# Attention with 6-bit buckets ahead of two feed-forward stages: key bits by full-height matmuls, reciprocals by transposes, values in two groups

**Profile.** How to read it: one execution, slowest core, us unless ns; L and a number is a source line. 1 busy time by engine, 2 the same in 40 slices (tenths; PEclk the granted TensorE clock), 3 DMA queues, 4 the chain that set the end, 5 groups by cost and what they waited for, 6 DMA issues and landing times.

```text
span 1604.8 us, 17875 instructions
## 1 busy us (share of the span) xinstructions
PE 1582.7 (99%) x7409; PEld 1279.9 (80%) x7409; DVE 461.4 (29%) x812; ACT 459.2 (29%) x750; POOL 386.7 (24%) x193
## 2 busy tenths in 40 slices
PE   8999999999999999999999999999999999999999
PEld 6776667788888878888888888888888888888887
DVE  6777775111111223221121211211112112112121
ACT  5666655544444411211121121121121112112110
POOL 4454353444444400210120040031021012004000
PEclk8999999999999999999999999999999999999999
DMA  4222220432322300110120020020011002001000
GB/s 151 65 84 80 69 73 1 158 99 92 105 92 94 104 0 1 54 52 0 32 74 0 12 94 0 1 79 27 1 53 53 0 28 77 0 7 47 27 27 27
DMA packets 26400, 81.89 MB, mean 51 GB/s; under 512 B 3152, under 2 KB 5328, under 8 KB 26320
## 3 DMA queue, kind: packets, MB, share of 16 engines
q1 hardware_dynamic: 26320, 80.76, 15.4%
HBM read 74.85 MB, written 3.15 MB: 49 GB/s over the span
## 4 chain that ended last, share of the span: by engine, by line
PE 81%; DVE 0%; ACT 0%; DMA 0%; issue 0%; DVEq 0%
PE wide_ps L543 13%; PE wide_ps L545 13%; PE wide_ps L544 13%; PE ps L768 11%; PE ps L770 11%; PE ps L769 11%; PE ps L697 3%; PE ps L698 3%; PE ps L699 3%; DMA staged<-slices 0%; DVE out_sb L970 0%; PE wide_ps L734 0%; PE wide_ps L733 0%; PE wide_ps L756 0%; ACT L886 0%; ACT w_hi_late L818 0%
## 5 line engine op out<-in xcount | busy, mean ns | idle before, releaser
L846 ACT ACTIVATE g_hi<-wide_ps 128x512 fp32r<-128x512 f32 x192 | 114.8, 598 | 870.8 <-PE wide_ps L545 870.8
L943 DVE SCALAR_TENSOR_TENSOR g_lo<-wide_ps,g_hi 128x512 fp32r<-128x512 f32 x192 | 132.8, 692 | 778.5 <-ACT g_hi L846 778.5
L656 POOL TENSOR_TENSOR w_lo_early<-staged,w_hi_early 128x1024 fp32r<-128x1024 f32 x52 | 124.4, 2392 | 773.7 <-ACT w_hi_early L818 773.7
L543 PE MATMUL wide_ps<-x_hi,w_hi_early 128*128 128x512 f32 x480 | 188.3, 392 | 3.9 <-DVE g_lo L921 3.5
L545 PE MATMUL wide_ps<-x_hi,w_lo_early 128*128 128x512 f32 x480 | 187.7, 391 | 0.0
L544 PE MATMUL wide_ps<-x_lo,w_hi_early 128*128 128x512 f32 x480 | 187.7, 391 | 0.0
L543 PE MATMUL wide_ps<-x_hi,w_hi_late 128*128 128x512 f32 x480 | 186.8, 389 | 0.0
L545 PE MATMUL wide_ps<-x_hi,w_lo_late 128*128 128x512 f32 x480 | 186.7, 389 | 0.0
L544 PE MATMUL wide_ps<-x_lo,w_hi_late 128*128 128x512 f32 x480 | 186.7, 389 | 0.0
L656 POOL TENSOR_TENSOR w_lo_late<-staged,w_hi_late 128x1024 fp32r<-128x1024 f32 x56 | 133.6, 2393 | 162.8 <-ACT w_hi_late L818 162.8
L768 PE MATMUL ps<-w_hi_late,g_hi 128*128 128x512 f32 x384 | 149.9, 390 | 0.0
(11 more groups left out here) (122 smaller groups left out, 2205.7 us busy)
## 6 DMA issues: line engine op xcount, KB each, us to landing
staged<-slices SPq DMA_DIRECT2D x108, 512.0 KB, 3.5
q_raw<-q_t SPq DMA_DIRECT2D x16, 384.0 KB, 3.1
k_raw<-k_t SPq DMA_DIRECT2D x16, 384.0 KB, 4.4
v_sb<-v_p SPq DMA_DIRECT2D x16, 192.0 KB, 2.5
out<-out_sb SPq DMA_DIRECT2D x12, 256.0 KB, 2.0
q_mask<-q_st SPq DMA_DIRECT2D x14, 192.0 KB, 2.9
w_raw<-slices SPq DMA_DIRECT2D x4, 512.0 KB, 6.4
gate_raw<-w_gate SPq DMA_DIRECT2D x1, 256.0 KB, 6.7
```

Source lines behind the costliest of these rows:

```text
L543: pe.matmul(dst, w_hi[:, cols], shared.x_hi[:, c, xs], start=(c == 0), stop=False)
L656: pool.tensor_tensor(w_lo[u % 8], staged[:, u % 4, :], as_f32(w_hi[u % 8]), ALU.subtract)\
L846: act.activation(g_hi[:, j % 4, :], hid[j % 2][:, :], ACT.Relu).then_inc(expert_hi, 1)
L943: dve.scalar_tensor_tensor(out=g_lo[:, j % 4, :], in0=hid[j % 2][:, :], scalar=0.0, in1=as_f32(g_hi[:, j % 4, :]), op0=ALU.max, op1=ALU.su ...
```

**Old kernel.**

| | before |
|---|---|
| median of the runs | 1606.31 us |
| profiled execution, own time | 1606.63 us |
| its span | 1604.8 us |
| PE busy | 1582.7 us (99%) |
| DVE busy | 461.4 us (29%) |
| ACT busy | 459.2 us (29%) |
| POOL busy | 386.7 us (24%) |
| granted TensorE clock, mean | 0.994 of full |

**Computes.**

```python
def _attn_ref(q, k, v, proj):                  # q, k, v: (2, 8, 768, 64), proj: (64, 6)
    q_bits = (np.einsum('bhsd,dk->bhsk', q, proj) > 0)
    k_bits = (np.einsum('bhsd,dk->bhsk', k, proj) > 0)
    q_bucket = np.sum(q_bits * powers, axis=-1)
    k_bucket = np.sum(k_bits * powers, axis=-1)
    mask = q_bucket[:, :, :, None] == k_bucket[:, :, None, :]
    scores = np.where(mask, scale * np.matmul(q, k.transpose(0, 1, 3, 2)), -1000000000.0)
    attn = np.exp(scores - np.max(scores, axis=-1, keepdims=True))
    attn = attn / (np.sum(attn, axis=-1, keepdims=True) + 1e-09)
    return np.matmul(attn, v)

def _moe_ref(x, w_in, w_out):                  # x: (1536, 512), d_ff 2048
    h = x @ w_in
    return (h * np.tanh(softplus(h))) @ w_out

def _moe2_ref(x, w_gate, w1, w2):              # 8 experts, d_ff 1024 each
    P = np.exp(x @ w_gate - max)               # then 8 rounds of row and column normalising
    for e in range(8):
        out += P[:, e:e + 1] * (np.maximum(x @ w1[e], 0.0) @ w2[e])
    return out
```

**Change tried.** The low part of the key bits was a matmul of 64 rows on the top half of `pk_st`; it is now a matmul of all 128 rows, on a tile `pk_top` of its own, whose lower half is zero. GpSimd fills the upper half of `pk_top` at the start, VectorE clears its lower half and that of `k_mask`. The reciprocals are spread by three transposes instead of three matmuls with the identity. The values of a chunk are summed in steps 1 and 4 of the next (six matmuls in a group instead of four) instead of steps 1, 3 and 5.

```diff
--- before.py
+++ after.py
@@ -79,6 +79,7 @@
         pq_hi = sb("pq_hi", [P, 2, P], F32R)
         pq_lo = sb("pq_lo", [P, 2, P], F32R)
         pk_st = sb("pk_st", [P, 2, P], F32R)
+        pk_top = sb("pk_top", [P, 2, P], F32R)
         consts = sb("mask_rows", [P, 6])
         one = sb("one", [P, 1])
         q_bits = sb("q_bits", [P, S], BF16)
@@ -98,6 +99,7 @@
         consts_loaded = sem("consts_loaded")
         first_loaded = [sem(f"first_loaded{i}") for i in range(4)]
         proj_ready = sem("proj_ready")
+        mask_cleared = sem("mask_cleared")
         head_parts = sem("head_parts")
         q_copied = [sem(f"q_copied{i}") for i in range(4)]
         first_highs = sem("first_highs")
@@ -199,6 +201,7 @@
             pool.wait_ge(proj_ready, 6)
             pool.tensor_tensor(pk_st[D:P, :, :], p_raw[D:P, :, :], as_f32(pk_st[D:P, :, :]), ALU.subtract)\
                 .then_inc(proj_ready, 1)
+            round_high(pool, pk_top[0:D, :, :], p_raw[0:D, :, :], one[0:D, :]).then_inc(proj_ready, 1)
 
             def split(h):
                 slot, raw = h % 4, h % 2
@@ -222,7 +225,7 @@
                 pool.tensor_tensor(x_slice(x_lo, pair), o_norm[:, :], as_f32(x_slice(x_hi, pair)),
                                    ALU.subtract).then_inc(x_lo_ready, 1)
 
-            pool.wait_ge(proj_ready, 7)
+            pool.wait_ge(proj_ready, 8)
             for pair in range(1, PAIRS):
                 if pair >= 3:
                     x_low(pair - 3)
@@ -276,7 +279,7 @@
                         if side == 0:
                             parts += [(pq_hi[:, j, :], q_st[:, slot, cols]), (pq_lo[:, j, :], q_st[:, slot, cols])]
                         else:
-                            parts += [(pk_st[:, j, :], k_hi[:, slot, cols]), (pk_st[0:D, j, :], k_mask[0:D, slot, cols])]
+                            parts += [(pk_st[:, j, :], k_hi[:, slot, cols]), (pk_top[:, j, :], k_mask[:, slot, cols])]
                     for i, (w, x) in enumerate(parts):
                         last = pe.matmul(score_ps[item % 2][:, c, 0:HS], w, x, start=(i == 0), stop=(i == 3))
                 last.then_inc(items_ready, 1)
@@ -301,12 +304,12 @@
                     if c >= 1:
 
                         pe.wait_ge(recips_moved, c)
-                for kt in (2 * part, 2 * part + 1):
+                for kt in range(3 * part, 3 * part + 3):
                     for side in range(2):
                         last = pe.matmul(out_ps[c % 2][D * side:D * side + D, 0:HS],
                                          v_sb[:, (2 * pair + side) % 4, kt, :], p_turned[:, c % 2, side, kt, :],
                                          start=(kt == 0), stop=(kt == QT - 1))
-                if part == 2:
+                if part == 1:
                     last.then_inc(out_ready, 1)
 
             def reciprocals(c):
@@ -316,8 +319,7 @@
                     pe.wait_ge(normed, c)
                 for t in range(3):
                     rows = inv_wide[:, t, :, :].rearrange("p j d -> p (j d)")
-                    last = pe.matmul(out_ps[(c + 1) % 2][:, t * P:(t + 1) * P], rows, ident[:, :],
-                                     start=True, stop=True)
+                    last = pe.transpose(out_ps[(c + 1) % 2][:, t * P:(t + 1) * P], rows, ident[:, :])
                 last.then_inc(recips_ready, 1)
 
             def step(n):
@@ -325,8 +327,8 @@
                 w, i = divmod(n, CS)
                 if n + 2 < STEPS:
                     scores(n + 2)
-                if w >= 1 and i in (1, 3, 5):
-                    values(w - 1, i // 2)
+                if w >= 1 and i in (1, 4):
+                    values(w - 1, i // 3)
                 turn(n)
                 if w >= 1 and i == 3:
                     reciprocals(w - 1)
@@ -340,6 +342,8 @@
                 pe.transpose(turn_ps[0][:, 0:P], ident[:, :], ident[:, :])
             pe.wait_ge(proj_ready, 7)
             bits(0, 0)
+            pe.wait_ge(proj_ready, 8)
+            pe.wait_ge(mask_cleared, 2)
             bits(0, 1)
             scores(0)
             scores(1)
@@ -352,7 +356,6 @@
             hidden_tile(pe, shared, shared.hid[0], 0, 0)
             values(CHUNKS - 1, 0)
             values(CHUNKS - 1, 1)
-            values(CHUNKS - 1, 2)
             reciprocals(CHUNKS - 1)
             pe.wait_ge(shared.slice_lo, 2)
             hidden_tile(pe, shared, shared.hid[1], 1, 0)
@@ -433,6 +436,9 @@
                 if s == 7 and pair + 1 < PAIRS:
                     key_bits(pair + 1)
 
+
+            dve.memset(as_f32(k_mask[D:P, :, :]), 0.0).then_inc(mask_cleared, 1)
+            dve.memset(as_f32(pk_top[D:P, :, :]), 0.0).then_inc(mask_cleared, 1)
             for h in range(2):
                 dve.wait_ge(first_highs, h + 1)
                 dve.tensor_tensor(q_st[D:P, h, :], q_raw[D:P, h, :], as_f32(q_st[D:P, h, :]), ALU.subtract)\
```

**After the run.** Change in run time: +1.1%.

The changed kernel takes 1625.94 us (median of 4 runs, 1621.35 to 1626.51), the kernel before 1606.59 us in the same comparison (4 runs). The medians lie 19.3 us apart; the ratio of the runs is 1.0107, with a 95% interval of 1.0085 to 1.0129: 1.1% slower. The profiled execution of the changed kernel is the fastest of the four, 1621.35 us with a span of 1619.5 us and a mean granted clock of 0.991 of full; the others had 0.987 to 0.988. So the profile shows most of the loss, not all of it.

The account below looks back on a forecast made before the run. PE was taken to bound the attention only just, VectorE second. Step 3 waits +1.2 us, GpSimd at the invert +5 or -5, key masks +4, start and last pair giving back 3: 1609.5 us, range 1599 to 1617.

Parts of the forecast that it names:

- the odd chunks: Right half of step 3, key masks in the chain: about 1.3 us more wait in seven, -0.6 us net each.
- the even chunks: Right half of step 3: about 1.7 us more wait in six, +1 us net each, before GpSimd decides.
- the chance for the even chunks: Whether VectorE's invert starts behind or ahead of GpSimd's next operation: +5 or -5 us over six chunks.
- its bad side: Invert waits out GpSimd's 1.47 us operation and its spreading copy the one behind: +5 us over six even chunks.
- the good side: Invert slips in ahead of GpSimd's operation: -5 us over six even chunks.
- +1 us in six chunks and -0.6 in seven: Net waits in step 3 of even and odd chunks, summed by the prediction to +1.2 us in all.
- The work removed: PE work saved by key bits, reciprocals and fewer changes between values and transposes: 2.65 us a pair, some 20 in all.
- The two times that the prediction gives for it: 8 records take 1.44 us, 24 take 4.02: given for about 0.3 us a chunk from one change less.
- the 0.84 us that the sum had: How much later the invert starts against GpSimd, at 119.29, just as the next 1.47 us operation has begun.
- the collision of the key masks with the low part of x: In odd chunks the key masks, now earlier, meet GpSimd's 1.84 us low part of x: +4 us.
- The start and the last pair: The start and last pair of the attention give back 3 us.
- The rival: Invert slips in ahead of GpSimd, key masks don't collide, waits stay short: 1599 us; chance of faster 0.22.

**Why the prediction was wrong.**

The attention runs in chunks of six steps, even and odd in turn. In each step VectorE moves the right PSUM bank out before PE may fill it again, and between the moves it has a chain of other work: in even chunks the inverse of the row sums, in odd ones the key masks too. The cause of the loss is that the change moved the values, the matmuls of p times v, out of step 3 of a chunk. They had covered the end of this chain; without them PE waits, 26.1 instead of 6.1 us in all. Moving them costs 27.5 us (1598.5 us with key bits and reciprocals changed and the values where they were, 1625.9 us with all of it) and the two other parts gain 7.8 us; with the second group of values in step 3 instead of 4 the changed kernel took 1594.3 us. Most of the wait is VectorE waiting for GpSimd: with GpSimd's two kinds of long operation cut short (its splits of heads and its low parts of x, on 16 of 768 columns, work left out) the changed kernel took 1600.2 us, below the 1606.6 us of the kernel before, and PE's waits for the right bank were 9.1 us.

The prediction said 1609.5 us, 1599 to 1617, most likely slower; the time was 1625.9 us. The direction and the mechanism were right, the size was not. The steps that failed are three terms of its sum: the odd chunks, put at nothing in all and measured at +5.1 us; the even chunks, put at 6 us plus or minus 5 and measured at +13.1; and the clock, not in the sum. Even with the chance for the even chunks on its bad side the terms give 1613.5 us (1603.5 on the good side), 12 us too little. One small slip is in the sum as well: +1 us in six chunks and -0.6 in seven make 1.8 us, not 1.2. In the following, a part is the time from the spread of the reciprocals in one chunk to that in the next. Point by point:

- **PE bounds the attention only just, VectorE is second, and most of what leaves PE is off the path.** Right. PE was busy for 11.4 us less, and its waits for the right bank grew from 6.1 to 26.1 us.
- **The work removed is 2.65 us a pair: 1.45 of key bits, and in each chunk 0.3 of reciprocals and 0.3 for one group of values less.** The size was right where nothing waits. Key bits went from 2.94 to 1.48 us for eight matmuls, and the spread of the reciprocals from 0.59 to 0.25 us until the next scores. Alone they made the kernel 5.9 and 2.9 us faster, some 60% of what PE no longer does. Two groups instead of three gave 0.28 us a chunk with step 3 filled, and nothing with step 3 empty. The two times that the prediction gives for it, of 8 and of 24 records, stand in none of its rows, and they alone make 0.15 us for one change (3 x 1.44 - 4.02 over two).
- **Even chunks: 1 us net each, and 5 us more or less by chance of where the inverse meets GpSimd.** The chance fell on the bad side, and the rest was a little short. The sum put the start of the inverse at the very boundary of a GpSimd operation. In the trace after it starts 0.12 to 0.15 us behind such a boundary in three of six even chunks and takes 3.4 us instead of the 2.5 before, the 0.84 us that the sum had, so that PE waits 2.9 us. In the three others it takes 2.2 to 2.3 us and PE waits 1.7 to 1.8, but each of these stands behind an odd chunk that half clock (TensorE at 1.2 instead of 2.4 GHz) had delayed, which costs as much again. Where it did slip in, its spreading copy met the next operation, and the inverse took 2.2 us: the good side of the coin did not bring what the sum had for it. The parts into even chunks grew by 1.7 to 2.5 us, 13.1 us over six; with the clock kept up by idle transposes they grew by 2.0 us each, where the sum on its bad side has 1.8. The prediction averaged a coin that it should have kept as two outcomes.
- **Odd chunks: -0.6 us each, and 4 us in all for the collision of the key masks with the low part of x.** The collision came as described, 2.27 us for the key masks instead of 1.16, but it was priced at little more than half. Five parts into odd chunks grew by 0.67 us and more and the sixth by 0.16, 5.1 us over six, where the terms give about nothing. With GpSimd's operations cut short such a part took 17.52 us, 0.43 less than before, near the -0.6 of the sum; with its low part of x at full length and only the splits cut it took 18.61. So the collision costs 1.1 us a chunk, all that it holds VectorE, where 4 us over six or seven chunks is 0.6 to 0.7. The waits say the same: the estimate was 1.3 us and the collision, and by the starts in the trace the two halves of step 3 stand 2.7 us later than without a wait (the left half at 144.76 instead of 143.80, the right half 2.01 us behind it instead of 0.29). The idle times that a profile gives, 0.79 and 1.49 there, are counted from the modelled ends of matmuls and come out some 0.2 us short each.
- **The start and the last pair give back 3 us.** The start gave 2.1 us, but the last three parts took 1.6 us more.
- **The clock.** Not in the sum at all. Behind six of the waits of the changed kernel PE worked at half clock for some microseconds, and in the kernel with the values alone regrouped twelve value records took 2.90 us so instead of 2.16. In the windows from 100 to 280 us of the changed kernel the granted clock fell to 0.91 to 0.97 of full; with twelve idle transposes put into each wait of step 3 it was 1.00 and the kernel took 1621.7 us instead of 1625.9 (the intervals of the two ratios overlap, so this part is shown in kind and only roughly in size).
- **The rival, that the inverse slips in ahead and the time is 1599 us.** It fell on both conditions: in each of the six even chunks the inverse was held by GpSimd, if only in its copy, and the key masks met the low part of x in the odd ones. With both kinds of GpSimd's operations cut short, which takes both away (and leaves work out), the changed kernel did take 1600.2 us.

What stays open: the profile holds the fastest of the four runs of the changed kernel, and what made the three others 4 to 5 us slower, beyond a granted clock of 0.987 to 0.988 instead of 0.991, has no trace. A part may be the 1.4 to 2.8 us of half clock behind the first wait of the feed-forward, which only this profile of the 17 lacks. With GpSimd cut short, the values moved alone still cost about 9 us (1614.6 against 1605.5 us, where only the splits are cut); the waits of 1.20 us in odd and 0.30 us in even chunks that the trace shows there are of that order, but no run took them away one by one.

**What to carry to other kernels.**

Before matmuls are moved or merged on the engine that bounds, ask what runs on the other engines beneath them: the longest chain of another engine should lie under the longest stretch of matmuls. Here a group moved from step 4 to step 3 of a chunk was worth 31.7 us, and then moving the inverse of the row sums, one link of the chain, into the step just ahead of that group was worth some 5 us more (1594.3 to 1589.0 us); one step later still, beside the start of GpSimd's series, it made 1619.3 us. The same move of the inverse with three groups of values made 1609.9 us, against 1598.5 with the inverse where it was: where a short operation meets another engine's series has to be looked up for each order anew. A sum whose sign depends on which of two operations starts first, within 0.1 us, is two outcomes and not one in the middle, each with what follows from it. Here the range held both, and the time lay outside it, since the waits behind them were priced too low and the clock that falls behind a wait was not priced at all. And distances between starts, not idle times, are the measure of a wait behind pipelined matmuls.

**What the runs showed of the hardware.**

- Some VectorE operations wait for the end of a running GpSimd operation, whatever their own size: the addition on six columns took 0.16 us alone and 1.3 to 1.7 us beside one in the changed kernel, and so with the spreading copy (0.36 and 1.7 to 1.8 us) and the key masks (1.16 and 2.27 us for two). Others do not: the reciprocal of six columns took 0.19 us in all 16 cases, one of them (at 124.81 us) in the middle of a GpSimd operation, and the copies from PSUM 0.55 us in all 96.
- When a VectorE operation has been let in, the next one meets GpSimd's next operation: inverses took 0.8 us alone and 2.2 to 3.4 us beside a series of operations of 1.5 to 1.8 us with gaps of 0.08 us.
- Matmuls of 64 rows between matmuls of 128 rows started 0.37 us apart, and all of 128 rows 0.175 us apart, for the same 384 columns. The Trainium skill (TensorEngine Tiling (Array Packing), "Key Properties") says that a change of the tiling mode drains TensorE; the trace agrees in kind.
- Half clock followed some waits and not others of the same length: in the kernel with the values alone regrouped, none of six waits of 1.20 us and four of six of 2.6 us; in the changed kernel two of three of 2.9 us, and three of five waits of 1.49 us for VectorE that stand just behind 0.6 to 0.8 us of waiting for ScalarE.
- Behind the wait of 3.5 to 4.0 us for `g_lo`, 16 of 17 profiles show half clock for some matmuls, and one, that of the changed kernel, shows none: 2.6 us between two executions that no edit explains.
